# Two heads of a pair in two halves of the partitions for the first three tiles, and another order of the first turns

## The chip, the cores and the metric

The program runs on one core of a Trainium2 chip. A core has five engines that each work off a list of instructions in order and wait for one another by semaphores: TensorE (PE: matmuls; PEld is its loading of weights), VectorE (DVE), ScalarE (ACT), GpSimd (POOL) and SyncE (SP), which here issues nearly all transfers. The metric is the device time of one execution in microseconds (us); less is better.

## The reference

Inputs: q, k and v of 2 batches, 8 heads, 768 positions and 64 columns a head; weights of two feed-forward blocks.

```python
scores = q @ k.T / 8 - slope[head] * dist       # keys kept: the first 8, and the last 96 up to the query
a = softmax(scores)                             # all other keys are masked
x = (a @ v) with the heads side by side         # 1536 tokens x 512
h = x @ w_in                                    # 1536 x 1024
solu = h * softmax(h)
x = layer_norm(solu) * g_ln @ w_out             # 1536 x 512
xn = rms_norm(x) * rms_g
out = (silu(xn @ w_gate) * (xn @ w_val)) @ w_down   # 1536 x 1536, then 1536 x 512
```

## The kernel before

The 1536 tokens are 12 tiles of 128; the 8 heads of a tile are 4 pairs. A pair is numbered n = 4 x tile + p. A tile sees 232 keys: 8 global ones, 96 of the tile before and its own 128. The host lays out, for each pair, 64 rows (the columns of a head) of 720 numbers: the keys of head one, the keys of head two, 232 each, and the queries of both, 128 each.

Every matmul whose result must be exact to float32 is done by halves: a number is rounded to the short form (hi) by ScalarE, and VectorE subtracts to get the rest (lo). For the scores this is done with the contraction: head columns are only 64, so the row block of a pair is loaded twice, into partitions 0 to 63 and 64 to 127 (`load_qk`, line 517). ScalarE rounds all 720 columns (`round_qk`, line 767); VectorE's `split_qk` writes the rest of the keys (`k_lo`, 464 columns, line 1195) and, in the lower 64 partitions alone, replaces the rounded queries by their rest (256 columns, line 1196). One matmul over 128 partitions then gives (query hi + query rest) times keys hi, a second one the same times the keys' rest (`score_pair`, lines 1605 and 1606): two matmuls of 232 columns a head, four a pair.

The way of a pair: load (SyncE), `round_qk` (ScalarE), `split_qk` (VectorE), `score_pair` (TensorE), `take_logits` (VectorE: scores plus bias, and their maximum, line 1215), `exp_pair` (ScalarE, line 777), `turn_pair` (TensorE transposes the probabilities into the bank `turned`, line 1618), `copy_turned` (ScalarE copies them to SBUF, line 787), `mix_pair` (TensorE multiplies with the values into the bank `mixed`, line 1633; the two heads of a pair go to two halves of the columns of the array). When all four pairs of a tile are through, VectorE inverts the sums of the exponentials (`invert_sums`, lines 1221 to 1227), TensorE turns them (`turn_recip`), ScalarE copies them, and VectorE multiplies: `normalise_x`, line 1233, the product that makes the tile's x. ScalarE rounds it (`round_x`, line 800), VectorE splits it (`split_x`, line 1238), and `ffn_in` multiplies with w_in (lines 499 to 501), 24 matmuls of 512 columns in two halves n of the result, each in two parts of k. Softmax, layer norm and w_out follow: `max_hidden`, `exp_hidden`, `gate_hidden`, `measure_hidden` (the statistics, line 1264), `take_variance` (the seed of a square root), Newton steps on GpSimd, `apply_norm` (line 1284), `turn_ln`, `split_ln`, `ffn_out`.

The order on each engine is written out by hand in its `one_tile(t, even)`: four turns p = 0 to 3, in which the attention of tile t + 1 (its pair n = 4(t + 1) + p) goes beside the first block of tile t and the end of tile t - 1. t = -1 is attention of tile 0 alone (called the opening), t = 0 has attention of tile 1 and the first half of the feed-forward of tile 0 (stage 0), t = 1 is stage 1. In a turn, `score_pair` and `take_logits` are one pair ahead (n + 1), and `round_qk` and `split_qk` two or three ahead: `next_split` says which. The first tiles also bring the weights in: four blocks (two of w_in, two of w_out) in two halves each are loaded to `staging`, rounded by ScalarE (`round_block`) and split by VectorE (`split_block`: line 417 for w_in, line 421 for w_out) at the turns listed in `round_1` and, one turn later, in `split_1`. The bias tables: GpSimd writes those of the first tile of a batch for heads 2 to 7 (line 720), then, when VectorE's `local_distance(1)` is done, eight tables for all others (line 733); `take_logits` of pair 4 waits for all eight. SyncE's `one_tile` loads pairs, values and weight halves in a fixed order, each behind waits for its buffer.

After the tiles the second feed-forward block fills the rest of the time; it is not touched.

## Time and profile before

| | |
|---|---|
| median of 3 runs | 555.32 us (554.72 to 556.15) |
| the profiled execution | 552.79 us, span 550.8 us |
| TensorE busy | 518.7 us (94%) |
| VectorE busy | 434.6 us (79%) |
| ScalarE busy | 294.6 us (53%) |
| GpSimd busy | 103.0 us (19%) |
| mean granted TensorE clock | 0.988 |
| loads of query and key blocks | 96 issues of 180 KB |

The span is the time from the first to the last instruction; what lies around it is 2 us. Busy time of TensorE is modelled from pipelined matmuls. In the page's picture of 40 slices (13.8 us each) the digit is the busy share in tenths: TensorE starts with 2, 7, 8, 6 and has 9 from the fifth slice on. Starts in the timeline are us from the span's start.

### The profile page before, as it was taken

To read this page: it belongs to the slowest core of one execution; us is meant where nothing else is said; L and a number is where in the kernel's file an instruction comes from. 1 tells how busy PE (TensorE), PEld (TensorE's weight loads), DVE (VectorE), ACT (ScalarE), POOL (GpSimd) and SP (SyncE) were. 2 spreads that over 40 slices of the span, in tenths; PEclk is the share of its full clock that TensorE was granted. 3 is DMA by queue.
4 is the path that set the end of the run, shared out by engine and by line. 5 is a ranking of instruction groups with operands and counts; after the bars stand their busy time and mean duration, and the time that the engine had idled before them with its cause. 6 is when DMAs were issued, how large, how long until landed. Compare 5 with 4: busy or idle time off the path is not lost.

```text
span 550.8 us, 9394 instructions
## 1 busy us (share of the span) xinstructions
PE 518.7 (94%) x3061; PEld 438.4 (80%) x3061; DVE 434.6 (79%) x949; ACT 294.6 (53%) x649; POOL 103.0 (19%) x189
## 2 busy tenths in 40 slices
PE   2786999999999999999999999999999999999997
PEld 1565888888778788877899889888988988988896
DVE  4779978987889897877879857867976976886764
ACT  4768776788787678767756535322411422431210
POOL 4501022031402222333423140040040012000000
PEclk9978999999999999999999999999999999999999
DMA  8987243484444254001030011110120120100014
GB/s 196 235 221 207 72 120 100 119 237 131 123 128 120 82 169 123 25 1 40 0 116 1 22 56 32 45 40 1 38 76 0 38 76 0 38 0 2 1 44 185
DMA packets 23777, 44.89 MB, mean 82 GB/s; under 512 B 2876, under 2 KB 9032, under 8 KB 23736
## 3 DMA queue, kind: packets, MB, share of 16 engines
q1 hardware_dynamic: 23424, 44.38, 27.8%
q8 instruction: 21, 0.34, 0.3%
q14 instruction: 20, 0.16, 0.1%
q10 hardware_dynamic: 312, 0.01, 0.0%
HBM read 39.13 MB, written 5.24 MB: 81 GB/s over the span
## 4 chain that ended last, share of the span: by engine, by line
PE 71%; DVE 17%; ACT 6%; issue 4%; POOL 1%; DMA 1%; ACTq 0%; DVEq 0%; SPq 0%
PE hidden L499 9%; PE hidden L500 8%; PE hidden L501 8%; PE y_acc L499 3%; PE y_acc L501 3%; PE y_acc L500 3%; PE scores_a L499 3%; PE scores_a L500 3%; PE scores_a L501 3%; PE mixed L1633 2%; PE turned L1618 2%; DVE k_lo L1195 2%; PE scores_b L499 2%; PE scores_b L501 2%; DVE ln_lo L1289 2%
## 5 line engine op out<-in xcount | busy, mean ns | idle before, releaser
L906 ACT ACTIVATE pair_act_hi<-gate 128x512 fp32r<-128x512 f32 x20 | 12.6, 632 | 89.7 <-DVE gate L1403 89.7
L1418 DVE TENSOR_TENSOR out_acc<-hidden,out_acc 128x512 f32<-128x512 f32 x60 | 41.4, 690 | 14.2 <-PE hidden L501 12.8
L499 PE MATMUL hidden<-in_hi,xt_hi 128*128 128x512 f32 x96 | 42.9, 446 | 5.9 <-DVE xt_lo L1238 4.2
L787 ACT ACTIVATE probs_t<-turned 116x512 f32<-116x512 f32 x48 | 28.6, 596 | 36.8 <-PE turned L1618 36.7
L777 ACT ACTIVATE probs<-logits,neg_max 128x232 f32<-128x232 f32 x96 | 45.8, 483 | 1.0 <-DVE neg_max L1215 1.0
L767 ACT ACTIVATE qk_hi<-qk_raw 128x720 fp32r<-128x720 f32 x48 | 38.4, 801 | 10.2 <-PE scores_b L1606 5.6
L499 PE MATMUL y_acc<-out_hi,ln_hi 128*128 128x512 f32 x96 | 39.8, 414 | 0.0
L501 PE MATMUL hidden<-in_hi,xt_lo 128*128 128x512 f32 x96 | 38.9, 405 | 0.0
L500 PE MATMUL hidden<-in_lo,xt_hi 128*128 128x512 f32 x96 | 38.9, 405 | 0.0
L501 PE MATMUL y_acc<-out_hi,ln_lo 128*128 128x512 f32 x96 | 37.7, 393 | 0.0
L500 PE MATMUL y_acc<-out_lo,ln_hi 128*128 128x512 f32 x96 | 37.5, 391 | 0.0
L1195 DVE TENSOR_TENSOR k_lo<-qk_raw,qk_hi 128x464 fp32r<-128x464 f32 x48 | 30.6, 638 | 6.3 <-ACT qk_hi L767 6.2
L686 POOL TENSOR_SCALAR col<-seed_bits,col 128x1 f32<-128x1 f32 x12 | 7.3, 612 | 149.3 <-DVE seed_bits L1279 149.3
L743 POOL TENSOR_TENSOR sums<-w_raw 128x512 f32<-128x512 f32 x5 | 6.8, 1357 | 143.7 <-DMA w_raw<-w_val 130.4
L1618 PE MATMUL turned<-ident,probs 128*116 128x128 f32 x192 | 31.1, 288 | 1.6 <-ACT probs L777 1.6
L894 ACT ACTIVATE gate<-gate 128x512 f32<-128x512 f32 x36 | 22.7, 632 | 18.1 <-DVE gate L1367 16.5
L501 PE MATMUL hidden<-down_hi,pair_act_lo 128*128 128x512 f32 x80 | 31.5, 394 | 0.0
L500 PE MATMUL hidden<-down_lo,pair_act_hi 128*128 128x512 f32 x80 | 31.5, 394 | 0.0
L499 PE MATMUL hidden<-down_hi,pair_act_hi 128*128 128x512 f32 x80 | 31.4, 393 | 0.0
L1618 PEld LDWEIGHTS turned<-ident,probs 128*116 128x116 f32 x192 | 24.7, 142 | 7.9 <-ACT probs L777 2.0
L499 PEld LDWEIGHTS hidden<-in_hi,xt_hi 128*128 128x128 f32 x96 | 18.8, 195 | 10.6 <-DVE xt_lo L1238 6.6
L1215 DVE CUSTOM_DVE_ANT_0 logits<-scores_a,bias 128x232 f32<-128x232 f32 x48 | 18.9, 394 | 10.2 <-PE scores_b L1606 8.3
(245 smaller groups left out, 1666.6 us busy)
## 6 DMA issues: line engine op xcount, KB each, us to landing
qk_raw<-qk_pairs SPq DMA_DIRECT2D x96, 180.0 KB, 3.2
v_in<-v_windows SPq DMA_DIRECT2D x12, 448.0 KB
w_raw<-w_gate SPq DMA_DIRECT2D x6, 512.0 KB, 3.6
w_raw<-w_val SPq DMA_DIRECT2D x6, 512.0 KB, 4.6
down_raw<-w_down SPq DMA_DIRECT2D x6, 512.0 KB, 3.6
out<-out_acc SPq DMA_DIRECT2D x12, 256.0 KB, 2.0
staging<-w_in SPq DMA_DIRECT2D x4, 512.0 KB, 8.5
staging<-w_out SPq DMA_DIRECT2D x4, 512.0 KB, 6.9
```

Of the source, the lines that this page charges most:

```text
L499: pe.matmul(acc, hi, other_hi, start=first, stop=False)
L500: pe.matmul(acc, hi, other_lo, start=False, stop=False)
L501: return pe.matmul(acc, lo, other_hi, start=False, stop=last)
L767: nc.scalar.activation(qk_hi[:, p % 2], qk_raw[:, p], ACT.Copy).then_inc(qk_rounded, 1)
L777: nc.scalar.activation(probs[:, p % 2, h], logits[:, 2 * (p % 2) + h], ACT.Exp, bias=neg_max[:, even, head:head + 1], scale=-1.0, accum_ou ...
L787: nc.scalar.activation(probs_t[:, p], turned[0:HALF, :], ACT.Copy).then_inc(probs_t_ready, 1)
L894: nc.scalar.activation(gate[:, half], gate[:, half], ACT.Silu).then_inc(silu_ready, 1)
L906: nc.scalar.activation(act_of(j, u, half)[0], gate[:, half], ACT.Copy).then_inc(act_rounded, 1)
L1195: nc.vector.tensor_tensor(k_lo[:, p % 2], qk_raw[:, p, 0:KEYS], hi[:, 0:KEYS], ALU.subtract)
L1215: nc.vector.tensor_tensor_reduce(logits[:, 2 * (p % 2) + h], scores[h][:, 0:WIN], b, -S_SCALE, 3.0e38, ALU.add, ALU.min, neg_max[:, even, ...
L1418: nc.vector.tensor_tensor(out_acc[:, tt], o_ps[i % 2], out_acc[:, tt], ALU.add).then_inc(out_added, 1)
L1618: ins = pe.transpose(turned[0:HALF, at:at + P], probs[:, p % 2, h, half * HALF:(half + 1) * HALF], ident[:])
```

## The change

Tiles 0 to 2 (`COMPACT = 3`, pairs 0 to 11) keep the two heads of a pair in two halves of the partitions: partitions 0 to 63 get head one's keys and queries, 64 to 127 head two's. Each row is loaded in two runs of 232 numbers, one of keys and one that begins with the 128 queries (what follows them is not used), for one run of 720. ScalarE rounds 360 columns, VectorE subtracts 360 columns in all partitions in one instruction, and TensorE does four products (hi hi, hi lo, lo hi, lo lo) for each head with 64 rows of contraction, the two heads by turns: eight matmuls of 232 columns in place of four.

Beside this, orders change. VectorE copies the turned probabilities of tile 0 (`copy_first_turned`) in place of ScalarE, ahead of the splits of its turn and, at p = 3, behind `invert_sums`, which now stands ahead of the logits of pair 4. `local_distance(1)` moves from the end of the first turn to the place ahead of it, and the logits of tile 1 wait for their own bias tables and not for all eight. Roundings and splits of pairs and weight halves move by a turn here and there; the split of weight half (0, 0) moves behind the first `normalise_x`. In stage 0 TensorE does a quarter of `ffn_in` ahead of `turn_pair`. `measure_hidden` of tile 0 moves from the end of stage 0 to the first turn of stage 1, and `split_x` of tile 1 there ahead of `split_qk`. SyncE's order of loads follows.

```diff
-        round_1 = {(-1, 1): [(0, 0)], (-1, 3): [(0, 1)], (0, 0): [(1, 0), (1, 1)],
-                   (0, 2): [(2, 0)], (0, 3): [(2, 1)], (1, 0): [(3, 0)], (1, 1): [(3, 1)]}
-        split_1 = {divmod(pairs * t + p + 1, pairs): halves for (t, p), halves in round_1.items()}
+        round_1 = {(-1, 1): [(0, 0)], (-1, 3): [(1, 0)], (0, 0): [(1, 1)],
+                   (0, 1): [(2, 0)], (0, 3): [(2, 1)], (1, 0): [(3, 0)], (1, 1): [(3, 1)]}
+        split_1 = {(0, 0): [(0, 1)], (0, 2): [(2, 0)], (1, 0): [(2, 1)], (1, 1): [(3, 0)], (1, 2): [(3, 1)]}
+        COMPACT = 3
         LEAD = 2
+        def is_compact(n):
+            return n < COMPACT * pairs
         def next_split(t, p):
             n = pairs * (t + AHEAD) + p
-            if t < LEAD:
-                return n + 3
-            return None if (t, p) == (LEAD, 0) else n + 2
+            first = {(-1, 0): (2, 3), (-1, 3): (), (0, 0): (n + 2, n + 3), (LEAD, 0): ()}
+            return first.get((t, p), (n + 3,) if t < LEAD else (n + 2,))
...
                 for half in range(2):
-                    sp.dma_start(qk_raw[half * d:(half + 1) * d, p], qk_pairs[a, p]).then_inc(qk_loaded[p], 16)
+                    to = qk_raw[half * d:(half + 1) * d, p]
+                    if is_compact(n):
+                        to = to[:, 0:2 * WIN].rearrange("k (i n) -> k i n", i=2)
+                        start = n * d * QK + half * WIN
+                        queries = (KEYS, KEYS + P - WIN)[half]
+                        two_runs = bass.AP(qk_pairs.tensor, start, [[QK, d], [queries, 2], [1, WIN]])
+                        sp.dma_start(to, two_runs).then_inc(qk_loaded[p], 16)
+                    else:
+                        sp.dma_start(to, qk_pairs[a, p]).then_inc(qk_loaded[p], 16)
...
                     load_qk(2, 0)
+                    load_v(1, 1)
+                    load_qk(2, 1)
                     return
                 if t == 0:
                     finish_x(t, general)
-                    load_qk(2, 1)
-                    load_block(sp, 2)
-                    load_qk(2, 2)
-                    load_qk(2, 3)
-                    load_v(1, 1)
+                    for half in range(2):
+                        wait_split(sp, 0, half)
+                        load_half(sp, 2, half)
+                        load_qk(2, 2 + half)
...
-                nc.scalar.activation(qk_hi[:, p % 2], qk_raw[:, p], ACT.Copy).then_inc(qk_rounded, 1)
+                cols = slice(0, WIN + P if is_compact(n) else QK)
+                nc.scalar.activation(qk_hi[:, p % 2, cols], qk_raw[:, p, cols], ACT.Copy).then_inc(qk_rounded, 1)
...
                     if t == 0 and p == 0:
                         round_x(t, even)
+                        exp_pair(pairs, 1, 0)
+                        round_qk(n + 2, 2)
+                        round_qk(n + 3, 3)
...
+                    if (t, p) == (-1, 3):
+                        round_block(act, 0, 1)
                     if p == 3 and is_tile(a):
                         copy_recip(a)
...
             exp_pair(0, 0, 0)
+            round_qk(3, 3)
...
+                if is_compact(n):
+                    nc.vector.tensor_tensor(k_lo[:, p % 2, 0:WIN + P], qk_raw[:, p, 0:WIN + P], hi[:, 0:WIN + P],
+                                            ALU.subtract).then_inc(qk_split, 1)
+                    return
...
-                if n == pairs:
-                    dve.wait_ge(bias_others, heads)
+                elif n < 2 * pairs:
+                    dve.wait_ge(bias_others, 2 * p + 2)
...
+            def copy_first_turned(n, p):
+                dve.wait_ge(turned_ready, n + 1)
+                nc.vector.tensor_copy(probs_t[:, p], turned[0:HALF, :]).then_inc(probs_t_ready, 1)
...
+                    if t < 0 and p == 3:
+                        invert_sums(a, 1 - even)
+                        copy_first_turned(n, p)
+                    if t == 0 and p == 0:
+                        split_block(dve, 0, 0)
+                        split_x(t, even)
                     take_logits(n + 1, 1 - even if p < pairs - 1 else even, (p + 1) % pairs)
-                    if p == 3 and is_tile(a):
+                    if t < 0 and p < 3:
+                        copy_first_turned(n, p)
+                    if t >= 0 and p == 3 and is_tile(a):
                         invert_sums(a, 1 - even)
-                    if t == 0 and p == 0:
+                    if t == 1 and p == 0:
                         split_x(t, even)
...
+                    if (t, p) == (0, 1):
+                        split_block(dve, 1, 0)
+                    for ahead in next_split(t, p):
+                        split_qk(ahead, ahead % pairs)
+                    if (t, p) == (0, 1):
+                        split_block(dve, 1, 1)
+                    if t == 1 and p == 0:
+                        measure_hidden(t - 1)
                     if p == 0 and is_tile(t - 1):
                         take_variance(t - 1)
...
                     if p == 3 and is_tile(t):
                         gate_hidden(t)
-                        measure_hidden(t)
-                    if t == -AHEAD and p == 0:
-                        local_distance(1)
+                        if t > 0:
+                            measure_hidden(t)
...
             split_qk(1, 1)
+            local_distance(1)
...
                 pe.wait_ge(qk_split, n + 1)
+                if is_compact(n):
+                    if n >= 1:
+                        pe.wait_ge(logits_ready, 2 * n)
+                    parts = (qk_hi, qk_hi), (qk_hi, k_lo), (k_lo, qk_hi), (k_lo, k_lo)
+                    for i, (queries, keys) in enumerate(parts):
+                        for h in range(2):
+                            rows = slice(h * d, (h + 1) * d)
+                            ins = pe.matmul(scores[h][:, 0:WIN], queries[rows, p % 2, WIN:WIN + P],
+                                            keys[rows, p % 2, 0:WIN], start=i == 0, stop=i == len(parts) - 1)
+                    ins.then_inc(scores_ready, 1)
+                    return
...
-                    if first and p in (1, 2):
+                    if first and p == 0:
+                        ffn_in(t, even, 0, range(0, KM // 2))
+                    elif first and p in (1, 2):
                         ffn_in(t, even, p - 1, range(KM // 2, KM))
...
-                    if first and p in (0, 1):
-                        ffn_in(t, even, p, range(0, KM // 2))
+                    if first and p == 1:
+                        ffn_in(t, even, 1, range(0, KM // 2))
```

## Rows read from the trace of the kernel before

**Rows 1.** Busy time in 10 us stretches: engine busy (xinstructions), granted TensorE clock, DMA share, GB/s
```profile
50.00:60.00 10.00, 7.97 (x36) 6.50 (x37) 8.89 (x27) 7.09 (x17) 3.53 (x6) 0.83 0.58 158
60.00:70.00 10.00, 10.00 (x80) 8.30 (x79) 9.75 (x23) 5.94 (x15) 0.00 (x0) 1.00 0.15 39
```
**Rows 2.** Timeline, VectorE's products of line 1233: start us, us, instruction [idle before <-releaser]
```profile
26.77 0.69 DVE L1233 TENSOR_TENSOR x<-mixed,x 128x512 f32<-128x512 f32 x1 [0.45 <-ACT x L793]
...
48.79 0.68 DVE L1233 TENSOR_TENSOR x<-mixed,x 128x512 f32<-128x512 f32 x1
...
69.52 0.67 DVE L1233 TENSOR_TENSOR x<-mixed,x 128x512 f32<-128x512 f32 x1
```
**Rows 3.** Timeline of the opening, all engines, 12 to 25 us
```profile
12.49 0.40 DVE L1215 CUSTOM_DVE_ANT_0 logits<-scores_a,bias 128x232 f32<-128x232 f32 x1 [1.29 <-PE scores_b L1606]
...
14.26 0.56 PE L1605 MATMUL scores_a<-qk_hi 128*128 128x232 f32 x1 [0.95 <-DVE qk_hi L1196]
...
16.24 1.12 PE L1633 MATMUL mixed<-probs_t,v_in 116*64 116x128 f32 x8
...
17.30 0.56 PE L1605 MATMUL scores_a<-qk_hi 128*128 128x232 f32 x1
...
20.03 0.38 PE L1605 MATMUL scores_a<-qk_hi 128*128 128x232 f32 x1
...
23.82 0.40 DVE L1215 CUSTOM_DVE_ANT_0 logits<-scores_a,bias 128x232 f32<-128x232 f32 x1 [1.65 <-issue]
...
24.46 0.17 DVE L1221 TENSOR_SCALAR denom<-exp_sum 128x8 f32<-128x8 f32 x1
```
**Rows 4.** The same timeline, GpSimd's tables of the other tiles' bias
```profile
16.27 7.42 POOL L733 TENSOR_SCALAR bias<-gated 128x232 f32<-128x232 f32 x8 [3.91 <-DVE gated L1107]
```
**Rows 5.** Groups by shape, 0 to 70 us: xcount | busy us, mean ns | idle
```profile
L767 ACT ACTIVATE qk_hi<-qk_raw 128x720 fp32r<-128x720 f32 x15 | 12.0, 799 | 10.2 <-PE scores_b L1606 5.6 <-DMA qk_raw<-qk_pairs 4.6
...
L1195 DVE TENSOR_TENSOR k_lo<-qk_raw,qk_hi 128x464 fp32r<-128x464 f32 x15 | 9.6, 640 | 1.2 <-ACT qk_hi L767 1.2
L1196 DVE TENSOR_TENSOR qk_hi<-qk_raw,qk_hi 64x256 fp32r<-64x256 f32 x15 | 6.5, 435 | 0.2
...
L417 DVE TENSOR_TENSOR in_lo<-staging,in_hi 128x1024 fp32r<-128x1024 f32 x4 | 4.8, 1223 | 0.1
...
L1227 DVE COPY recip_wide<-recip 128x512 f32<-128x512 f32 x3 | 1.3, 427 | 0.1
...
L1099 DVE TENSOR_TENSOR gated<-rel,far 128x224 f32<-128x224 f32 x1 | 0.4, 393 | 0.0
```
**Rows 6.** Chain of waits, 0 to 110 us: start us, us, what
```profile
66.63 1.90 PE mixed L1633 x32
...
70.55 0.45 PE turned L1618 x4
```
**Rows 7.** Timeline, TensorE at both ends of stage 0's feed-forward
```profile
29.22 0.80 PE L499 MATMUL hidden<-in_hi,xt_hi 128*128 128x512 f32 x1 [0.57 <-DVE xt_lo L1238]
...
43.98 3.40 PE L1633 MATMUL mixed<-probs_t,v_in 116*64 116x128 f32 x32
```
**Rows 8.** Busy time in three short stretches, columns as in rows 1
```profile
5.00:9.00 4.00, 1.21 (x5) 1.11 (x5) 3.19 (x14) 1.68 (x3) 0.07 (x1) 1.00 1.07 253
22.00:24.00 2.00, 0.38 (x8) 0.13 (x4) 0.35 (x2) 1.29 (x2) 1.61 (x2) 1.00 1.01 358
...
43.60:46.90 3.30, 3.30 (x31) 2.97 (x31) 3.05 (x7) 3.30 (x10) 0.00 (x0) 0.50 1.06 286
```
**Rows 9.** Timelines of VectorE and of ScalarE, 46 to 57 us
```profile
46.28 1.28 DVE L1264 BATCH_NORM_STATS2 stats<-gated 128x6 f32<-128x512 f32 x2
47.48 1.40 DVE L421 SCALAR_TENSOR_TENSOR out_lo<-staging,gain_cols,out_hi 128x512 fp32r<-128x512 f32 x2
...
49.54 0.63 ACT L800 ACTIVATE xt_hi<-x 128x512 fp32r<-128x512 f32 x1
...
56.21 0.81 DVE L1284 TENSOR_SCALAR gated<-gated,moments,col 128x1024 f32<-128x1024 f32 x1 [0.62 <-POOL col L688]
```

More of the change, by code:

```diff
@@ L935, in one_tile @@
                         round_ln(t - 1, 0)
-                    if next_split(t, p) is not None:
-                        round_qk(next_split(t, p), next_split(t, p) % pairs)
+                    for ahead in next_split(t, p) if (t, p) not in ((-1, 0), (0, 0)) else ():
+                        round_qk(ahead, ahead % pairs)
                     if p == 3 and is_tile(t):
```

14 lines of the change are left out of this document (5 added, 9 removed).

## The prediction

> **What bounds the kernel now.** I read the busy time in 10 us stretches first. TensorE is busy 7.97 of 10 us at 50 to 60 and 10.00 at 60 to 70 [rows 1]; the page's 40 slices show the same step, lower digits before and nines behind it. So the steady part is TensorE's own, and a change that ends with tile 2 can move the end only by the amount by which the steady part begins earlier. For that I need a mark. I take the product that makes a tile's attention output (line 1233 on VectorE): the feed-forward stage of the tile hangs on it. Its starts are 26.77 (tile 0), 48.79 (tile 1) and 69.52 us (tile 2) [rows 2]; from the third on the two kernels run the same orders. The gain is 69.52 minus where the third will stand. What lies between the marks is the opening (to 26.77), stage 0 (22.02 us long) and stage 1 (20.73).
>
> The timeline shows what binds each. The opening: from 14.26 on TensorE runs score, turn and mix of a pair back to back, 14.26 to 17.30 to 20.03, some 3.0 us a pair [rows 3]; then VectorE stands 1.65 us before the logits at 23.82, on GpSimd's eight bias tables, which run from 16.27 for 7.42 us [rows 3, 4]. Stages 0 and 1 go at VectorE's pace more than at TensorE's: in stage 1 VectorE is busy 8.89 and then 9.75 of 10 us [rows 1], in stage 0 it waits by turns with TensorE.
>
> **Prices.** A score of a compact pair now needs one subtraction of 128x360 on VectorE for one of 128x464 (0.640) and one of 64x256 (0.435) [rows 5]. No 360-wide one is in the trace; it lies between the 224-wide at 0.393 and 0.640, by their line 0.53. So 1.07 becomes 0.53 for each of 12 pairs. ScalarE's rounding of 720 columns takes 0.799 [rows 5]; of 360 it lies between half of that and all; I take 0.50, nearer to half because the columns halve. The turned probs of tile 0 cost VectorE four copies of 116x512 out of PSUM: between 0.427 (recip_wide, 128x512) [rows 5] and 0.68 (the product, which reads PSUM) [rows 2]; I take 0.65.
>
> TensorE: eight matmuls with 64 rows of contraction for four with 128. If the two halves of the rows run side by side, the time stays; if not, it doubles. The nearest row is the mix, which puts two heads in two halves of the columns: 32 matmuls take 1.90 us, four turns of the same 128 columns 0.45, so two mixes take 0.119 against 0.112 for one turn [rows 6]: halves do overlap. I take the same time, and keep a doubling as the other end: 0.2 us a matmul at the low clock, so 0.85 a pair, and 0.45 at the high one. Below nothing it can't go: the columns streamed stay the same. A change of the array's division costs something too: mix after turn takes 1.06 us (16.24 to 17.30) [rows 3], where the long mix gives 3.40/16 = 0.21 a step [rows 7], 0.85 for four; 0.21 is left over. At the high clock 1.90 - 16 x 0.112 leaves 0.11. The score before had one such change (from mix), now there is a second (to turn): I take 0.15 a pair. The Trainium skill ("TensorEngine Tiling (Array Packing)", section Key Properties) says that a change of the tiling mode drains TensorE. The trace agrees, at 0.1 to 0.2 us; by the rule at all 12 scores, in and out, it would be 24 x 0.15 = 3.6 us of TensorE time, and with all of that on the path the gain of 2.3 below would be a loss of 0.9 (0.45 of it is counted there).
>
> Loads: 24 loads carry two runs of 928 bytes a row for one of 2880, 116 KB for 180. While packets of 2880 bytes run (5 to 9 us) the engines are full at 253 GB/s, 11.4 ns a packet; while the 2 KB packets of the weights run (22 to 24 us) they move 358, 5.7 ns a packet [rows 8]. So a run of 928 bytes costs between 3.7 ns (2880's price by bytes) and 5.7 (the next larger packet's). The tightest user is the second weight block, which ScalarE rounds ahead of xt at 22.5 in the chain below: 2048 runs lie ahead of it at 5.7, 11.7 us, with 2.04 MB of values and weights at 358 GB/s, 5.7 us, and some 2 us to the first packet: 19.4 at the dear end. ScalarE waits for these loads in the trace of before now and then; in the chain below each rounding waits longer for a score than for its load, so I count 0 at both ends.
>
> **The opening.** The first split starts as before, behind VectorE's set-up, and ends 0.54 earlier [rows 5]. Logits 0, behind the bias set-up, then start 0.5 earlier, and split 1, itself 0.5 shorter, lets score 1 start 1.05 earlier, so logits 1 stand at 11.45 for 12.49 [rows 3]. The local distances (three instructions, the longest 0.393 [rows 5], so under 1.2) move ahead of logits 1: VectorE waits 1.3 there for the scores anyway (split 1 ends at 10.15), so they cost nothing; without that wait they would cost up to 1.2. Then the new step bites: the copy of turned probs 0 stands ahead of split 2. The turn follows score 1 (start 11.2, 1.1 long), so the copy runs 12.35 to 13.0 and split 2 to 13.55. Score 2 starts at 13.55 for 14.26: of 1.05 only 0.7 is left. From there TensorE's cadence goes on, 3.04 and 2.73, each 0.15 longer: score 4 at 19.6 for 20.03. On VectorE logits 3 end at 18.65, copy 2 (turn 2 ends at 19.0) at 19.65, split 5 at 20.2, and the inversion of the sums starts there, ahead of logits 4 instead of behind them. Before it started at 24.46 and the product stood 2.31 later [rows 2, 3]; so now 22.5 for 26.77, a gain of 4.3. Three things make it: the bias stall (1.65), the split of the first weight half, 1.22 [rows 5], which moves behind the product, and the logits.
>
> **Stage 0.** The moved split (1.2) now stands between the product (0.6 to the next instruction) and split_x (of the same shape, 0.7): 22.5 + 0.6 + 1.2 + 0.7 gives the first feed-forward matmul at 25.0 for 29.22. From that matmul to the long mix is 14.76 us (29.22 to 43.98) [rows 7]. Turn 4 now stands behind six feed-forward matmuls; score 6 stands behind it, and VectorE's logits 6 behind that, one turn later: +1.0. The first half of the third weight block (1.40 [rows 9]) moves in front of the sum inversion: +1.4. Splits 6 to 10 cost 5 x 0.53 where 7 to 10 cost 4 x 1.07: -1.6. Sum 15.5, so the mix starts at 40.5. It took 3.40 because the granted clock was 0.50 (1.2 of 2.4 GHz) in 43.6 to 46.9 [rows 8], after a stretch with long pauses of TensorE; the pauses stay, so I leave it low: ends at 43.9. Before the product stood 4.81 behind the mix's start, since the measure of tile 0 and the weight half lay between; both are away, so it follows at 44.0 for 48.79. Gain 4.8.
>
> **Stage 1** gives back. 20.73 us, plus the measure of tile 0 moved in here (1.28 [rows 9] with what overlaps: 1.25), minus 0.53 for split 11 (12 to 14 are full). Split_x moves ahead of split 11 and so waits for ScalarE: its xt rounding started at 49.54, 2.2 behind the mix's end at 47.3 [rows 7, 9]; with a rounding 0.3 shorter ahead of it, split_x can start 2.65 behind the mix, VectorE is free at 1.35: +1.25. And between the seed of the Newton steps and the norm lay 3.6 us of VectorE work (split_x, a weight half, logits, a full split) and a wait of 0.62 [rows 9], sum 4.2; now 3.05 of work lies there, so the wait grows by 0.5. Sum 23.2: the third product stands at 67.2 for 69.52. Gain 2.3 us.
>
> The profiled execution took 552.79 us (span 550.8), 2.53 under the median of 555.32. So 550.5 as a profile, and 553.0 as a median.
>
> **Rivals.** *The mix at the high clock* (W): TensorE's work is denser in stage 0, and the clock falls at other places. Then the mix takes 1.9, as in the steady part, and the gain is 3.8: 551.5; with the first feed-forward group, which also ran at the low clock, 2 us more: 549.5. Against it: the pauses before the mix stay.
> *Halves one after another* (S): the row halves, unlike the column halves, don't overlap or drain at each change. Its place is TensorE's cadence in the opening: scores 1 to 3 0.85 each, score 4 0.6, score 0 0.65 (the bias set-up hides the rest), in stage 0 scores 6 and 7 some 0.9, in stage 1 0.45: 5.2 in all, so 2.9 slower than before: 558.2. It decides from 2.3 of 5.2 on: when a compact score costs over 0.4 us more than now at the low clock. For it: no row has two halves of the rows. Against it: the mix.
> *Stage 1 gives back more* (D): the low clock falls on the start of stage 1 as well. Then score 9 and turn 8, which stand ahead of xt, take 0.6 and 0.5 longer, split_x and the Newton steps behind it move by 1.1, and the opening's 0.4 of cadence may be lost: gain 0.8, 554.5. For it: in stage 1 TensorE pauses longer than in stage 0. Against it: before, the clock was back when the mix ended.
>
> **Chances.** The forecast 0.43 (own range 551.5 to 554.5), W 0.26, D 0.14, S 0.17. About 0.3%, 1.7 us, is what can be told from no change. Faster takes 0.33 of the forecast and W whole, 0.59; no change takes 0.10 of the forecast, 0.11 of D and 0.03 of S, 0.24; slower 0.03 of D and 0.14 of S, 0.17. The range goes from W's low end to short of S: 549.3 to 557.0.
>
> **What would show it.** The products' starts: 22.5, 44.0 and 67.2. Score 2 at 13.55 behind a copy; score 4 at 19.6; no wait of the logits for GpSimd. Eight score matmuls within 0.6 us at the high clock show the overlap, 0.9 would be S. In stage 1 a pause of VectorE before split_x of over 1 us and one of 1.1 before the norm. A third mark at 65 or below with a mix of 1.9 is W. An opening mark later than 24 makes the prediction wrong in its first term; a third mark at 69 makes it wrong in the last.

## The result, and the profile after

The changed kernel takes 551.1 us in the median of five runs (550.02 to 551.66), the kernel before 554.72 on the same chip (554.5 to 556.15): a ratio of 0.9944, interval 0.9925 to 0.9963. Faster by 3.1 us by the ratio, then, and by more than 0.3%. The profiled execution is the fastest of the five, 550.02 us with a span of 548.2. The starts of VectorE's three products are called marks below, as in the prediction's sums; they are those of one execution.

The timeline of the changed kernel, VectorE's products (now line 1261), answers to [rows 2]:

```profile
22.61 0.69 DVE L1261 TENSOR_TENSOR x<-mixed,x 128x512 f32<-128x512 f32 x1 [0.52 <-ACT x L806]
...
43.22 0.69 DVE L1261 TENSOR_TENSOR x<-mixed,x 128x512 f32<-128x512 f32 x1 [2.68 <-PE mixed L1684]
...
65.72 0.68 DVE L1261 TENSOR_TENSOR x<-mixed,x 128x512 f32<-128x512 f32 x1
```

Against 26.77, 48.79 and 69.52 before, the marks stand 4.16, 5.57 and 3.80 earlier. The third one's 3.80 is kept, but for 0.15 lost at tile 6, to the last add of the kernel (544.06 for 547.72). The span shows only 2.6 of it because the time behind that add was 1 us longer in this execution.

The busy time in the stretches of [rows 1]: TensorE is busy as long as before in both together (17.93 us for 17.97), but the low clock that stood in 50 to 60 is not there:

```profile
50.00:60.00 10.00, 8.22 (x48) 6.36 (x47) 8.96 (x22) 7.02 (x16) 2.30 (x6) 1.00 0.31 93
60.00:70.00 10.00, 9.71 (x75) 7.88 (x74) 8.95 (x31) 5.87 (x15) 1.76 (x4) 1.00 0.21 56
```

The opening in the timeline, which answers to [rows 3]: score 2 stands behind the copy of turned probs 0 and split 2, as forecast; score 4 takes 0.71 where score 2 takes 1.20, since the clock has risen between them; the inversion at 19.69 and the logits of tile 1 at 21.37 no longer wait for GpSimd.

```profile
11.97 0.69 DVE L1245 COPY probs_t<-turned 116x512 f32<-116x512 f32 x1
12.57 1.15 DVE L1216 TENSOR_TENSOR k_lo<-qk_raw,qk_hi 128x360 fp32r<-128x360 f32 x2
...
13.15 0.56 PE L1646 MATMUL scores_a<-qk_hi 64*128 64x232 f32 x1 [1.50 <-DVE k_lo L1216]
...
19.44 0.37 PE L1646 MATMUL scores_a<-qk_hi 64*128 64x232 f32 x1
...
19.69 0.16 DVE L1249 TENSOR_SCALAR denom<-exp_sum 128x8 f32<-128x8 f32 x1
...
21.37 0.39 DVE L1239 CUSTOM_DVE_ANT_0 logits<-scores_a,bias 128x232 f32<-128x232 f32 x1
```

The groups by line and shape give the new prices, beside [rows 5] (busy us, mean ns of one | idle before):

```profile
L1216 DVE TENSOR_TENSOR k_lo<-qk_raw,qk_hi 128x360 fp32r<-128x360 f32 x12 | 6.3, 541 | 0.0
L1245 DVE COPY probs_t<-turned 116x512 f32<-116x512 f32 x4 | 2.8, 690 | 0.8 <-PE turned L1669 0.8
...
L781 ACT ACTIVATE qk_hi<-qk_raw 128x360 fp32r<-128x360 f32 x12 | 5.9, 498 | 8.6 <-PE scores_b L1646 6.7 <-DMA qk_raw<-qk_pairs 1.9
```

Stages 0 and 1 in the timeline, for [rows 7, 9]. VectorE has finished tile 0's gate by 40.55 and then waits 2.68 for a mix that takes 3.57; in stage 1 it waits before split_x (45.54) and before the norm (52.84), with the measure (46.66) between:

```profile
25.09 0.51 PE L503 MATMUL hidden<-in_hi,xt_hi 128*128 128x512 f32 x1 [1.96 <-DVE xt_lo L1266]
...
39.33 1.22 DVE L1283 TENSOR_TENSOR gated<-hidden,gated 128x1024 f32<-128x1024 f32 x1
39.54 3.57 PE L1684 MATMUL mixed<-probs_t,v_in 116*64 116x128 f32 x32
...
45.54 0.69 DVE L1266 TENSOR_TENSOR xt_lo<-x,xt_hi 128x512 fp32r<-128x512 f32 x1 [0.99 <-ACT xt_hi L813]
46.66 1.28 DVE L1292 BATCH_NORM_STATS2 stats<-gated 128x6 f32<-128x512 f32 x2
...
52.84 0.81 DVE L1312 TENSOR_SCALAR gated<-gated,moments,col 128x1024 f32<-128x1024 f32 x1 [0.98 <-POOL col L701]
```

Why the mix is slow is in the windows (columns as in [rows 1]), cut where the clock is low; it is granted 0.50 (1.2 of 2.4 GHz) three times there, at the first feed-forward matmuls, at the mix and at the feed-forward of tile 1:

```profile
26.00:29.40 3.40, 3.40 (x17) 2.44 (x16) 1.83 (x4) 1.27 (x4) 0.00 (x0) 0.51 0.86 240
39.80:43.00 3.20, 3.20 (x32) 2.91 (x28) 0.74 (x1) 2.06 (x5) 0.00 (x0) 0.50 0.24 61
46.60:49.90 3.30, 3.30 (x11) 2.61 (x10) 3.16 (x11) 1.76 (x3) 0.93 (x1) 0.50 0.63 150
```

### The profile page after: what moved, and what is told of

It is laid out like the page before. It is cut to its first block, busy times and chain, and to the rows that moved or that the text cites. A ratio compares the mean times of both kernels' runs of the same rounds, so it can differ in the third digit from the quotient of the medians.

```text
span 548.2 us, 9478 instructions
## 1 busy us (share of the span) xinstructions
PE 519.6 (95%) x3109; PEld 437.4 (80%) x3109; DVE 430.3 (78%) x941; ACT 289.2 (53%) x645; POOL 101.9 (19%) x189
## 4 chain that ended last, share of the span: by engine, by line
PE 71%; DVE 17%; ACT 5%; issue 4%; POOL 1%; DMA 1%; ACTq 0%; DVEq 0%; SPq 0%
PE hidden L503 8%; PE hidden L504 8%; PE hidden L505 8%; PE y_acc L503 3%; PE y_acc L505 3%; PE y_acc L504 3%; PE mixed L1684 3%; PE scores_a L503 3%; PE scores_a L504 3%; PE scores_a L505 3%; PE turned L1669 3%; DVE ln_lo L1317 2%; PE scores_b L503 2%; PE scores_b L505 2%; PE scores_b L504 2%
## 5 line engine op out<-in xcount | busy, mean ns | idle before, releaser
L800 ACT ACTIVATE probs_t<-turned 116x512 f32<-116x512 f32 x44 | 26.3, 598 | 37.6 <-PE turned L1669 37.5
L781 ACT ACTIVATE qk_hi<-qk_raw 128x720 fp32r<-128x720 f32 (+1 forms) x48 | 34.7, 725 | 9.0 <-PE scores_b L1646 6.7
L907 ACT ACTIVATE gate<-gate 128x512 f32<-128x512 f32 x36 | 22.8, 632 | 18.1 <-DVE gate L1395 16.5
L1219 DVE TENSOR_TENSOR k_lo<-qk_raw,qk_hi 128x464 fp32r<-128x464 f32 x36 | 22.9, 637 | 5.0 <-ACT qk_hi L781 5.0
L1684 PE MATMUL mixed<-probs_t,v_in 116*64 116x128 f32 x384 | 26.7, 294 | 0.0
```

What stands on the lines that cost most here:

```text
L781: nc.scalar.activation(qk_hi[:, p % 2, cols], qk_raw[:, p, cols], ACT.Copy).then_inc(qk_rounded, 1)
L800: nc.scalar.activation(probs_t[:, p], turned[0:HALF, :], ACT.Copy).then_inc(probs_t_ready, 1)
L907: nc.scalar.activation(gate[:, half], gate[:, half], ACT.Silu).then_inc(silu_ready, 1)
L1219: nc.vector.tensor_tensor(k_lo[:, p % 2], qk_raw[:, p, 0:KEYS], hi[:, 0:KEYS], ALU.subtract)
L1684: ins = pe.matmul(mixed[h * d:(h + 1) * d, p * P:(p + 1) * P], v_in[:, even, half, head * d:(head + 1) * d], probs_t[:, p, h, half], start ...
```

## The experiments

All ratios are to runs of the kernel before on the same chip. The table has them with the marks of each profile; "stage 0" and "stage 1" are the distances between marks. The marks are of one execution, the medians of 4 to 12, so marks and medians can differ by a microsecond or two.

| kernel | first, second, third product | stage 0 | stage 1 | median | ratio (interval) |
|---|---|---|---|---|---|
| before | 26.77, 48.79, 69.52 | 22.02 | 20.73 | 553.6 to 554.7 | 1 |
| changed | 22.61, 43.22, 65.72 | 20.61 | 22.50 | 551.1 | 0.9944 (0.9925 to 0.9963) |
| orders_alone | 24.62, 44.78, 69.73 | 20.16 | 24.95 | 555.3 | 1.0036 (1.0022 to 1.0050) |
| compact_alone | 23.33, 43.16, 63.67 | 19.83 | 20.51 | 547.8 | 0.9899 (0.9885 to 0.9914) |
| compact_own | 22.62, 42.43, 62.62 | 19.81 | 20.19 | 547.0 | 0.9903 (0.9875 to 0.9932) |
| measure_back | 22.93, 43.33, 65.45 | 20.40 | 22.12 | 549.0 | 0.9921 (0.9895 to 0.9947) |
| mix_early | 22.49, 41.36, 65.14 | 18.87 | 23.78 | 548.6 | 0.9905 (0.9891 to 0.9920) |
| rows_serial | 22.20, 43.58, 67.90 | 21.38 | 24.32 | 551.0 | 0.9936 (0.9913 to 0.9959) |
| turn_first | 22.88, 42.87, 66.85 | 19.99 | 23.98 | 551.0 | 0.9958 (0.9938 to 0.9978) |
| pauses_filled | 23.08, 40.70, 63.16 | 17.62 | 22.46 | 545.8 | 0.9867 (0.9849 to 0.9885) |
| before_filled | 26.78, 47.79, 68.08 | 21.01 | 20.29 | 551.1 | 0.9951 (0.9937 to 0.9964) |
| orders_filled | 24.60, 44.45, 67.76 | 19.85 | 23.31 | 551.0 | 0.9958 (0.9943 to 0.9973) |
| layout_filled | 25.58, 45.39, 65.01 | 19.81 | 19.62 | 547.6 | 0.9885 (0.9865 to 0.9905) |
| all_filled | 24.53, 44.34, 63.97 | 19.81 | 19.63 | 547.0 | 0.9876 (0.9858 to 0.9894) |

**Which part carries it.** The layout and the orders, each by itself.

```diff
-        COMPACT = 3
+        COMPACT = 0
```

> The changed kernel with no compact pair (COMPACT = 0): loads, roundings, splits and score matmuls as in the kernel before, all new orders kept. Theory T (the engines' busy time sets the marks, so the compact layout carries most of the gain): each split is 1.07 again for 0.53 and each rounding 0.80 for 0.49; the opening loses 3 x 0.53 but keeps the bias stall's 1.65, first product at about 24.0 for 22.6; stage 0 is 5 x 0.53 = 2.6 longer on VectorE (less what its idle 2.7 before the product swallows, so 1 to 2.6), second product at 46 to 47; third at 69, within 1 of before's 69.5: 554 as a median. Rival O (the orders carry it, the splits lie beside TensorE's work): first product 22.9, third 66.3, 551.5 to 552.

Theory T holds in its direction and at the third mark, but the way there is another: 24.62, 44.78 (T: 46 to 47), 69.73, and the kernel is 0.36% slower than the kernel before. The orders shorten the opening by 2.15 and stage 0 by 1.86 and give back 4.22 in stage 1, in which the clock is low from 53.9 to 60.8.

compact_alone is the kernel before with only these parts of the diff:

```diff
+        COMPACT = 3
...
+                        two_runs = bass.AP(qk_pairs.tensor, start, [[QK, d], [queries, 2], [1, WIN]])
+                        sp.dma_start(to, two_runs).then_inc(qk_loaded[p], 16)
...
+                cols = slice(0, WIN + P if is_compact(n) else QK)
...
+                if is_compact(n):
+                    nc.vector.tensor_tensor(k_lo[:, p % 2, 0:WIN + P], qk_raw[:, p, 0:WIN + P], hi[:, 0:WIN + P],
...
+                    parts = (qk_hi, qk_hi), (qk_hi, k_lo), (k_lo, qk_hi), (k_lo, k_lo)
...
```

> The kernel before with its own orders, and the compact layout and two-run loads for the 12 pairs of tiles 0 to 2, nothing else. Theory T: the eight bias tables on GpSimd still hold the first logits of tile 1, so the opening gains at most what stands behind them (the stall grows): first product 25.5 to 26.3 for 26.8; stage 0 gains 4 x 0.53 = 2.1 on VectorE, stage 1 another 0.5: third product at 66.0 to 66.9, which is a gain of 2.6 to 3.5, 551 to 552: then the new orders add little on top. Rival O: the splits are hidden behind the long low-clock mix and TensorE, third product within 1 of 69.5, 554 or more.

T's direction, beyond its size: the third product at 63.67, 5.85 before that of the kernel before and 2.05 before that of the changed kernel. The opening was misread by T: it gains 3.44, for half of the bias stall goes by itself (0.78 is left of 1.65). GpSimd's eight tables start when VectorE has written the distances, and those come earlier when the splits are shorter: 13.10 for 16.27 [rows 4]. Four splits stand ahead of them, which makes some 2.2 of the 3.17. Another 0.63 is VectorE's first instruction, which waits for the transfer of n_local and starts at 4.82 for 5.45. It starts at 4.82 to 5.17 in all kernels with the smaller loads and at 5.30 to 5.47 in the four without. The timeline of compact_alone (VectorE's first instruction, GpSimd, VectorE and the marks):

```profile
4.82 0.17 DVE L1080 CAST bounds_f<-bounds_i 128x4 f32<-128x4 int32 x1 [4.82 <-DMA bounds_i<-n_local]
...
13.10 7.18 POOL L746 TENSOR_SCALAR bias<-gated 128x232 f32<-128x232 f32 x8 [2.15 <-DVE gated L1121]
...
20.41 0.40 DVE L1233 CUSTOM_DVE_ANT_0 logits<-scores_a,bias 128x232 f32<-128x232 f32 x1 [0.78 <-PE scores_b L1624]
...
23.33 0.69 DVE L1251 TENSOR_TENSOR x<-mixed,x 128x512 f32<-128x512 f32 x1 [0.97 <-ACT x L807]
...
43.16 0.68 DVE L1251 TENSOR_TENSOR x<-mixed,x 128x512 f32<-128x512 f32 x1
...
63.67 0.67 DVE L1251 TENSOR_TENSOR x<-mixed,x 128x512 f32<-128x512 f32 x1
```

So the new orders, put on top of the layout, cost 2 us at the third mark, and the ratios agree (0.9944 and 0.9899, with intervals apart). compact_own adds the one piece of them that the 0.78 above asks for:

```diff
-                if n == pairs:
-                    dve.wait_ge(bias_others, heads)
+                elif n < 2 * pairs:
+                    dve.wait_ge(bias_others, 2 * p + 2)
```

> The kernel before's orders with the compact layout (as in compact_alone), and one thing more: the first logits of tile 1 wait for their own two bias tables and not for all eight. There the eight ended at 20.28 and the logits stood 0.78 for them and the score, until 20.41. Theory B (the tables are the last to come): logits at 19.75 to 19.9, first product 22.7 for 23.3, and half of that at the third mark, 63.4: 547.5. Rival E (ScalarE's copy and exponentials behind it decide): first product within 0.3 of 23.3, third 63.7, 547.8.

B in the trace: the first mark at 22.62, 0.71 earlier, and the third at 62.62. The medians (547.0, 547.8) can't be told apart.

**Do the halves of the rows run side by side?**

```diff
-                    for i, (queries, keys) in enumerate(parts):
-                        for h in range(2):
+                    for h in range(2):
+                        for i, (queries, keys) in enumerate(parts):
```

> The changed kernel with the eight matmuls of a compact score in another order: the four of the first head (rows 0 to 63), then the four of the second (rows 64 to 127), instead of by turns. Theory H (the two halves of the rows run side by side only where they stand next to each other, and that is what kept the score's price at that of before): a score takes 0.75 longer at the low clock (3 further pairs at 0.2 and a bit) and 0.35 to 0.45 at the high one; four at the low and eight at the high clock make 6 us of TensorE time, of which the opening's and stage 0's scores stand in the chain from split to logits: first product 24.5 to 25.5 for 22.6, third 69 to 71 for 65.7, 554 to 556. Rival N (the halves overlap in any order, or scores have slack): no mark moves by over 0.5, 551.

H falls: the opening is not longer (first mark 22.20) and the median is that of the changed kernel. Here is the timeline of rows_serial, the weight loads of score 0. The program has the four of scores_a first and then the four of scores_b, yet each of b starts 0.01 behind its partner of a:

```profile
7.20 0.28 PEld L1646 LDWEIGHTS scores_a<-qk_hi 64*128 64x128 f32 x1 [1.39 <-DVE k_lo L1216]
7.21 0.28 PEld L1646 LDWEIGHTS scores_b<-qk_hi 64*128 64x128 f32 x1
7.37 0.33 PEld L1646 LDWEIGHTS scores_a<-k_lo,qk_hi 64*128 64x128 f32 x1
7.38 0.33 PEld L1646 LDWEIGHTS scores_b<-k_lo,qk_hi 64*128 64x128 f32 x1
```

The third mark of this profile (67.90) is later because the clock was low in 38.3 to 45.1 and 55.4 to 58.8; the runs of this kernel lie between 547.4 and 552.0. The experiment could not make the halves run one after another, so rival S has no run of its own; that they overlap is shown.

**What stage 1 gives back.** First the measure of tile 0, put back to where VectorE waits 2.68:

```diff
-                    if t == 1 and p == 0:
-                        measure_hidden(t - 1)
...
-                        if t > 0:
-                            measure_hidden(t)
+                        measure_hidden(t)
```

> The changed kernel with the measure of tile 0's hidden values (1.25 us on VectorE) back at the end of stage 0, where VectorE now stands 2.68 us before the product. Theory T (stage 1 goes at VectorE's pace, so work taken out of it comes off whole): second product at 43.2 as in the changed kernel, third 1.25 earlier, 64.5 for 65.7; 549.9 for 551.1. Rival X (split_x waits for ScalarE's rounding and the norm for GpSimd, so stage 1 keeps its length): third product 65.2 to 65.7, 550.6 to 551.1.

By the marks rival X is right (65.45), but not for its reason; the medians (549.0 and 551.1, ratios 0.9921 and 0.9944 with overlapping intervals) do not decide. The norm does come 1.16 earlier. Then TensorE takes 1.05 for a turn that took 0.60 in the changed kernel, and VectorE waits 0.93 for what comes behind it. The timeline of measure_back:

```profile
51.68 0.81 DVE L1312 TENSOR_SCALAR gated<-gated,moments,col 128x1024 f32<-128x1024 f32 x1 [0.98 <-POOL col L701]
...
54.99 1.05 PE L1666 MATMUL turned<-ident,probs 128*116 128x128 f32 x4
...
57.56 0.69 DVE L1317 TENSOR_TENSOR ln_lo<-turned_x,ln_hi 128x512 fp32r<-128x512 f32 x1 [0.93 <-ACT ln_hi L826]
```

The low clock is at 53.8 to 57.2 here; in the changed kernel it had ended at 49.9. mix_early shows the same with a larger gain at the second mark:

```diff
+                    if first and p > 0:
+                        mix_pair(a, 1 - even, p - 1)
-                    if p == 3:
+                    if p == 3 and first:
+                        mix_pair(a, 1 - even, 3)
+                    elif p == 3:
                         mix_tile(a, 1 - even)
```

> The changed kernel with tile 1's mix done pair by pair inside stage 0, each pair one turn behind its turned probs as tile 0's are, so that only the last 8 of 32 matmuls stand at the end. Theory T (the product waits for the mix alone, VectorE is free at 40.55): last mix starts at 39.5 and takes 0.9 even at the low clock, product at 40.6 to 40.8 for 43.22, a gain of 2.5; split_x then waits for ScalarE, which has a weight block until 41.9, a queue rounding and a copy ahead of xt: it starts at 43.6 for 45.5, so 1.9 of the 2.5 stays: third product 63.8, 549.2 for 551.1. Rival C (the matmuls moved earlier hold up scores and feed-forward groups ahead of them by 3 x 0.45 at the high clock, more if the clock falls earlier): mix ends at 41.8 or later, third product 64.6 to 65.7, 550 to 551.

Neither theory has it whole: the second product gains 1.86 (T: 2.5), the third 0.58, in C's range without C's late mix. By the ratios the gain on the changed kernel is larger, 0.39% or 2.2 us; the profile here is of the slowest of four executions, that of the changed kernel of the fastest of five. TensorE pauses 1.98 before the turn of the normed values, and the clock is low in 52.8 to 56.2, as the timeline of mix_early shows in the turn at 54.94:

```profile
41.36 0.69 DVE L1261 TENSOR_TENSOR x<-mixed,x 128x512 f32<-128x512 f32 x1 [0.22 <-PE mixed L1684]
...
52.06 0.65 PE L1734 MATMUL turned_x<-ident,gated 128*128 128x128 f32 x4 [1.98 <-DVE gated L1312]
...
54.94 1.06 PE L1669 MATMUL turned<-ident,probs 128*116 128x128 f32 x4
```

What is given back thus moves with the low stretch. That the low stretch follows the pauses was now the theory to test.

**The pauses and the clock.** First one order undone, which was to cut the pause before the first feed-forward matmul:

```diff
-                    if first and p == 0:
-                        ffn_in(t, even, 0, range(0, KM // 2))
-                    elif first and p in (1, 2):
+                    if first and p in (1, 2):
...
-                    if first and p == 1:
-                        ffn_in(t, even, 1, range(0, KM // 2))
+                    if first and p in (0, 1):
+                        ffn_in(t, even, p, range(0, KM // 2))
```

> The changed kernel with one order undone: the turn of tile 1's first probs stands ahead of the first six feed-forward matmuls again, in TensorE's pause of 1.96 us before them, and not behind. Theory K (the unbroken pause brings the low stretch of 26.05 to 29.46): the pause is cut to about 1.3, the clock stays at 1.00 to 30, the feed-forward matmuls take 1.7 less; score 6 and logits 6 stand 1.0 to 2.5 earlier, second product at 41 to 42.5 (later low stretches may still fall on the mix), third 64 to 65, 549.5 to 550.5. Rival M (the order as such costs nothing, VectorE's work sets stage 0): second product 43 or later, third 65.5, 551.

Inconclusive: the pause is not cut. The turn itself waits for its probs, 1.87 us, since their logits stand behind the copy of turned probs 3 on VectorE. The clock falls there as in the changed kernel (26.5 to 29.9). The twelve executions of this one kernel do speak for the clock: the three with a mean granted clock of 0.994 or more took 548.1 to 549.9 us, the nine with 0.991 or less 550.4 to 554.1. The timeline of turn_first:

```profile
25.27 0.65 PE L1669 MATMUL turned<-ident,probs 128*116 128x128 f32 x4 [1.87 <-ACT probs L791]
```

Then the pauses filled with turns (transposes) of the identity matrix into a bank that is free, with nothing else changed:

```diff
+            def fill(n):
+                for _ in range(n):
+                    pe.transpose(y_acc[:, 0:P], ident[:], ident[:])
...
+                    fill({(0, 0): 14, (0, 3): 8, (1, 1): 6, (1, 2): 12}.get((t, p), 0))
...
+                    if (t, p) == (0, 3):
+                        fill(8)
```

> The changed kernel with turns of the identity into a free PSUM bank put into five pauses of TensorE, so that it doesn't stand still: 14 before the first feed-forward matmul (pause 23.1 to 25.1), 8 and 8 before tile 1's long mix (36.2 to 37.2, 37.8 to 39.0), 6 in stage 1 (45.4 to 46.3), 12 before the turn of tile 0's normed values (52.0 to 53.7); nothing reads them, and each group is shorter than its pause. Theory K (the low clock follows the pauses, and it is the low clock that makes the mix 3.57 and gives back in stage 1): granted clock 1.00 from 23 on, mix 2.0 for 3.57, second product at 40.0 to 41.3 for 43.2, third at 62.3 to 63.8 for 65.7, 547.5 to 549. Rival L (the low stretches come whatever TensorE does there, or turns don't count): clock and marks as in the changed kernel, 551, or later by the fillings that overhang.

K holds in each number, and the median is below its range. The windows of pauses_filled in the three stretches in which the changed kernel was slow, and its timeline:

```profile
26.00:29.40 3.40, 3.40 (x23) 2.66 (x22) 3.22 (x10) 1.91 (x7) 0.00 (x0) 1.00 0.80 234
39.80:43.00 3.20, 2.83 (x38) 2.21 (x33) 1.33 (x6) 2.78 (x6) 0.00 (x0) 1.00 0.32 78
46.60:49.90 3.30, 2.08 (x18) 1.53 (x17) 2.70 (x8) 1.80 (x6) 2.88 (x5) 1.00 0.55 176
```

```profile
23.54 1.75 PE L1848 MATMUL y_acc<-ident 128*128 128x128 f32 x14
...
25.56 0.50 PE L503 MATMUL hidden<-in_hi,xt_hi 128*128 128x512 f32 x1 [0.28 <-DVE xt_lo L1266]
...
38.62 1.97 PE L1684 MATMUL mixed<-probs_t,v_in 116*64 116x128 f32 x32
...
40.70 0.69 DVE L1261 TENSOR_TENSOR x<-mixed,x 128x512 f32<-128x512 f32 x1 [1.09 <-PE mixed L1684]
...
63.16 0.67 DVE L1261 TENSOR_TENSOR x<-mixed,x 128x512 f32<-128x512 f32 x1
```

The same mix takes 1.97 for 3.57, and 48 turns that nobody reads make the kernel 4.3 us faster by the ratios (0.9944 - 0.9867 = 0.0077 of 554) and 2.56 by the third mark. Of all kernels tried this one has the lowest ratio, though its interval overlaps those of layout_filled and all_filled below. The other three combinations of layout and orders have fills of the same kind in their own pauses, 76, 72 and 57 turns. before_filled, in the order of TensorE's work:

```diff
+                            fill(24)
                             turn_recip(a)
...
+                    fill({(1, 1): 11}.get((t, p), 0))
                     score_pair(n + 1, (p + 1) % pairs)
+                    fill({(0, 3): 8, (1, 1): 15}.get((t, p), 0))
...
                     turn_pair(n, p)
+                    fill({(0, 0): 4, (0, 1): 9}.get((t, p), 0))
...
+                    if (t, p) == (0, 3):
+                        fill(5)
```

> The kernel before with turns of the identity in seven pauses of TensorE (24 before the turned reciprocals of tile 0, 4 and 9 before feed-forward matmuls of tile 0, 8 and 5 before tile 1's long mix, 11 and 15 in stage 1); nothing reads them. Its trace has low stretches at 26.5 to 33.3, 43.5 to 47.0 and 53.8 to 57.2. Theory K (TensorE's clock is a cost of its own, of about the same size in both kernels): granted clock 1.00 there; the feed-forward group 1.5 to 2.5 shorter and the mix 1.5, but VectorE binds part of it: third product 66.5 to 68 for 69.5, 551 for 553.6; the change at the high clock is then worth 5 us (551 against the changed kernel filled, 545.8), more than the 2.6 to 3.6 that it shows unfilled. Rival F (the kernel before was held by the clock alone; filled it comes down as far as the changed one): 547 or less. Rival G (filling gives nothing here, since VectorE binds): 553 or more.

K: the granted clock is 1.00 and the kernel before gains 2.8 us (third mark 68.08, median 551.1). So the low clock of stages 0 and 1 cost the kernel before 2.8 and the changed one 4.3 (by the third marks 1.44 and 2.56), and at the high clock the change is worth 0.9951 - 0.9867 = 0.84%, 4.7 us (4.92 at the third mark).

orders_filled:

```diff
+                    fill({(1, 2): 10}.get((t, p), 0))
                     score_pair(n + 1, (p + 1) % pairs)
+                    fill({(0, 0): 14, (0, 3): 8, (1, 1): 10, (1, 2): 18}.get((t, p), 0))
...
+                    if (t, p) == (0, 3):
+                        fill(12)
```

> The new orders with no compact pair (as orders_alone), with the pauses of TensorE filled (14 before the first feed-forward matmul, 8 and 12 before tile 1's long mix, 10, 10 and 18 in stage 1). Theory T (layout carries the gain, also at the high clock): opening as in orders_alone, 24.6; second product 44 to 45; the low stretch of 54 to 61 goes, third 67.0 to 68.3 for 69.7: 551 to 553, no better than the kernel before filled. Rival P (the orders are good and only the clock hid it): third 65.5 or earlier, 549 or less, 2 us or more below the kernel before filled.

T: third mark 67.76, median 551.0, level with the kernel before filled. Stage 1 (23.31) takes back what opening and stage 0 gain, at the high clock too.

layout_filled:

```diff
+                            fill(9)
                             turn_recip(a)
...
+                    fill({(1, 1): 23}.get((t, p), 0))
                     score_pair(n + 1, (p + 1) % pairs)
+                    fill({(0, 3): 8, (1, 1): 4}.get((t, p), 0))
...
                     turn_pair(n, p)
+                    fill({(0, 0): 8, (0, 1): 5}.get((t, p), 0))
```

> The orders of the kernel before with the compact layout (as compact_alone), and the pauses of TensorE filled (9 before the turned reciprocals, 8 and 5 before feed-forward matmuls of tile 0, 8 before a turn, 23 and 4 in stage 1). Its only low stretch is 43.6 to 50.4. Theory Q (at the high clock the new orders cost nothing, they only brought pauses to places where the clock fell): stage 1 0.5 to 1 shorter, third product 62.7 to 63.2, 546 to 547, level with the changed kernel filled (545.8). Rival U (the new orders cost VectorE waits of their own: before split_x and the norm): third 62 or earlier, 545 or less, below the changed kernel filled by 1 or more.

Stages 0 and 1 together take 39.43 here and 40.08 in pauses_filled: at the high clock the new orders cost 0.65 in them (before the 0.7 that they save in the opening), less than U said. The total is above Q's and does not decide, because of the opening: the clock first rose at 24.0, in compact_alone at 19.3. The timeline of layout_filled: a turn waits 0.56 (ScalarE had waited 1.93 for a load, 1.28 in compact_alone), the turns stay at 1.10, and nine fills at the low clock overhang their pause.

```profile
17.25 1.11 PE L1647 MATMUL turned<-ident,probs 128*116 128x128 f32 x4 [0.56 <-ACT probs L791]
...
20.47 1.10 PE L1647 MATMUL turned<-ident,probs 128*116 128x128 f32 x4
...
22.56 1.87 PE L1826 MATMUL y_acc<-ident 128*128 128x128 f32 x9
```

The last one, compact_own with fills in its pauses (4 before turn_recip of tile 0, 8, 5 and 7 in stage 0, 23 and 7 in stage 1), has them in the opening too: 14 ahead of everything, 3 before score 0 and 4 before score 1.

```diff
             pe.wait_ge(ident_done, 1)
+            fill(14)
...
+            fill(3)
             score_pair(0, 0)
...
+                        fill({0: 4}.get(p, 0))
                         score_pair(n + 1, (p + 1) % pairs)
```

> Compact layout, the orders of the kernel before, the first logits of tile 1 waiting for their own bias tables (as compact_own), the pauses filled, and turns of the identity in the opening too: 14 ahead of everything, 3 before score 0, 4 before score 1. Theory V (the low clock of the opening, until 17 to 19 us, follows from TensorE's idle start): clock 1.00 from 8 to 12 us on, scores and turns of the opening at half their time, a pair's cadence 2.7 for 3.0 (VectorE and ScalarE then set it), first product at 20.5 to 21.8 for 22.6, third 60.5 to 61.8 for 62.6: 544 to 545.5. Rival W (the clock rises when it did, or the chain split, exponential, copy sets the opening): first product 22.3 to 22.8, third 62.3: 546 to 546.5, the fillings' worth of stage 1 alone.

V falls: the clock rose at 23.5 with the opening filled, and the first product came 1.9 later than in compact_own. W's marks (22.3 to 22.8 and 62.3) did not come either, and the median is that of compact_own. What decides when it first rises stays open; in the traces here the moment lies between 17.8 and 24.0.

## Why the prediction was right

The forecast was 553.0 with a gain of 2.3 at the third mark; the marks gained 3.8. Of the 1.9 between forecast and median 0.6 is the base (554.72 for 555.32) and 1.3 the larger gain. 551.1 lies just below the forecast's own range (551.5 to 554.5), and 3.8 is the gain that W had from a mix of 1.9. The mix took 3.57, so what came is the forecast's mechanism with a gain 1.5 too small, not W's. Some terms fit only in their sum, by luck.

*Prices*: right. 0.541 for 0.53, 0.498 for 0.50, 0.690 for 0.65. The row halves overlap, at starts 0.01 apart, and the eight matmuls of score 4 take 0.71 where the four of before took 0.70 (the sign had 0.6); S falls with that. The Trainium skill ("TensorEngine Tiling (Array Packing)", Key Properties) also says that different tiles of the array load and multiply in parallel; the trace agrees, whichever order the program has (7.20 and 7.21).

*Opening*: 22.61 for 22.5, score 2 at 13.15 for 13.55, score 4 at 19.44 for 19.6, the feed-forward start at 25.09 for 25.0. The marks fit, but three terms missed and made up for one another. The first split did not start "as before": VectorE's first instruction came 0.62 earlier. The distances did not cost nothing: logits 1 start 1.09 behind them, at 11.33, and in compact_alone, with the distances elsewhere, at 10.64. The profile puts that wait down to GpSimd, but the program waits there only for the scores and the pair's own two tables; the same 1.09 stands in all eight kernels with the new orders, and its cause is open. And from the inversion to the product passed 2.92 for 2.31, because TensorE still had turn 3 and a mix to do before it turned the reciprocals. Timelines of before, of the changed kernel and of compact_alone:

```profile
5.45 0.17 DVE L1066 CAST bounds_f<-bounds_i 128x4 f32<-128x4 int32 x1 [5.45 <-DMA bounds_i<-n_local]
...
4.83 0.17 DVE L1086 CAST bounds_f<-bounds_i 128x4 f32<-128x4 int32 x1 [4.83 <-DMA bounds_i<-n_local]
...
11.33 0.40 DVE L1239 CUSTOM_DVE_ANT_0 logits<-scores_a,bias 128x232 f32<-128x232 f32 x1 [1.09 <-POOL bias L733]
...
10.64 0.40 DVE L1233 CUSTOM_DVE_ANT_0 logits<-scores_a,bias 128x232 f32<-128x232 f32 x1 [1.30 <-PE scores_b L1624]
```

What the sum credits to the order of the distances and the own tables (the 1.65 of the bias stall) is about half the layout's, as compact_alone shows: with shorter splits VectorE gets to the distances sooner anyway. Of the 4.16 that the opening gains the layout alone brings 3.44 and the orders 0.7, which compact_own has from the own tables alone.

*Stage 0*: the step "sum 15.5" was 1.05 too long; from feed-forward start to mix 14.45 passed. It took the 14.76 of before as a base and added edits, without asking what part of the base was the low clock: low from 26.5 to 33.3 before, from 26.0 to 29.5 after. So the six matmuls ahead of turn 4 took 1.95, where the six ahead of score 6 before took 2.72, and logits 6 stand 0.38 later behind the feed-forward start, not 1.0. Nor does the sum name a wait of TensorE for a weight half that the new order of the splits removes; the timeline of before has it:

```profile
36.30 0.50 PE L499 MATMUL hidden<-in_hi,xt_hi 128*128 128x512 f32 x1 [1.28 <-DVE in_lo L417]
```

With the clock held up 13.06 pass (25.56 to 38.62 in pauses_filled). "The mix stays low" was right: 3.57 for 3.40. The second mark came 0.8 before the forecast.

*Stage 1 gives back*: right in kind and nearly in size. Split_x waits 0.99 for the 1.25 forecast, the norm wait grew by 0.36 for 0.5, and the measure stands in VectorE's way with its 1.28: 22.50 for 23.2, of 20.73. At the high clock the same stage goes from 20.29 to 22.46, plus 2.2 where the step said plus 2.5. Of the give-back, the measure's share could not be had back by moving it (stage 1 was 0.38 shorter, for 1.25): the low clock took its place.

*Rivals*: W named the right lever (the mix at 1.9) and expected it from the change itself, which did not bring it; filling did, and then the feed-forward groups gain too, as W's second price says. D has the low clock on the start of stage 1. A low stretch came there, but later, from 46.5 to 49.9: score 9 and turn 8, which D prices, ran at the high clock (turn 8 at 43.70 in 0.65), so D's price was never paid.

## What to carry to other kernels

Test a layout and the orders that come with it apart: here the layout alone is worth 5.85 us at the third mark, and the orders around it, which shift work from one stage to the next, cost 2 of them, mostly where the clock was low: in stages 0 and 1 they cost 2.77 (43.11 in the changed kernel, 40.34 in compact_alone) and, with the pauses filled, 0.65. Before you credit a gain or a loss in a stretch with pauses to an engine, look at the granted clock in it: price the stretch at one clock, in both kernels, and then the pauses separately. If TensorE has short pauses ahead of long groups, filling them with turns that nobody reads is a cheap way to see what the clock costs; fills that are longer than their pause hold up what follows, as in layout_filled.

## What the runs showed of the hardware

- The low clock came behind pauses of TensorE: in the changed kernel at 26.0 behind one of 1.96 us, at 39.7 behind 0.99 and 1.15, at 46.5 behind 0.35 and 0.88. It did not come behind every pause: one of 1.71 that ended at 53.71 had none behind it. The rows in it take nearly twice as long (3.57 and 1.97 for one mix). Turns of the identity into a free bank kept it at 1.00 from the first rise, 20.2, to the last add.
- Matmuls in two halves of the rows run side by side even if the program has all of one half before all of the other (loads of both halves 0.01 apart, 7.20 and 7.21).
- In the opening the page's clock says 1.00 while four turns take 1.10 and later 0.60 to 0.65: the clock's records begin only where it first rises (at 17.8 to 24.0). There the durations tell the clock, not the column.
- A small transfer landed earlier when the large ones beside it were smaller: VectorE's first instruction, which waits for n_local, starts at 4.82 to 5.17 with loads of 116 KB and at 5.30 to 5.47 with loads of 180 KB.
